# A reordered opening of a fused retention, rational feed-forward and mixture-of-experts kernel

## What was changed

Six edits, all in the opening and the first group. TensorE runs four matmuls on the zeroed state, whose result nobody reads, before the first scores, and six more after them. GpSimd's two weight subtractions wait for the third state. In VectorE's list, the fourth chunk of x and the subtractions of x come before the fourth state. The bias and modality loads are issued from ScalarE's queue at the start, with a semaphore of their own. The bias is computed right after the first mask instead of in the last steps of the first group. Two pieces of w_in are rounded and subtracted before the first group's steps, so that steps 0 and 1 take the last two pieces and steps 2 and 3 take none.

```diff
+        BIAS_IN = 16 * 2
 # SyncE
-            sp.dma_start(mod_bias_sb[:] ..., mod_bias ...).then_inc(const_late_in, 16)
-            sp.dma_start(modality_sb[:], modality ...).then_inc(const_late_in, 16)
 # TensorE
+            def keep_clock(n):
+                still = state[:].rearrange("d p e -> d (p e)")
+                for _ in range(n):
+                    nc.tensor.matmul(banks_of(0, GC - 1)[0][:, 0:PAIRS * D], still[:, 0:P], still, start=True, stop=True)
+
+            pe.wait_ge(zeroed, 1)
+            keep_clock(4)
             pe.wait_ge(opened_all, 1)
-            for piece, c in ((scores, 0), (scores, 1), (output, 0), (scores, 2), (output, 1), (scores, 3), (output, 2),
+            scores(0, 0)
+            keep_clock(6)
+            for piece, c in ((scores, 1), (output, 0), (scores, 2), (output, 1), (scores, 3), (output, 2),
                              (output, 3)):
                 piece(0, c)
             pe.wait_ge(x1_copied, opened(GC))
             pe.wait_ge(state_ready, opened(GC))
             for f in range(LAG):
                 mm1(0, f)
 # ScalarE
+            act.dma_start(modality_sb[:], modality ...).then_inc(bias_in, 16)
+            act.dma_start(mod_bias_sb[:] ..., mod_bias ...).then_inc(bias_in, 16)
             split_win(0)
...
             split_wout(0)
             split_wout(1)
+            split_win(WCH // 2)
+            split_win(WCH // 2 + 1)
...
-                    if first and f < WCH // 2:
-                        split_win(WCH // 2 + f)
+                    if first and f < WCH // 2 - 2:
+                        split_win(WCH // 2 + 2 + f)
 # GpSimd
             for c in range(GC):
                 scale_chunk(0, c)
+            pool.wait_ge(state_ready, opened(GC - 1))
             for i in range(2):
                 split_win_low(pool, i, win_lo_pool)
 # VectorE
             mask(0, 0)
+            bias_start()          # now waits for bias_in
+            for m in range(NM):
+                bias_of(m)
             mask(0, 1)
...
             copy_x1(0, 2)
+            copy_x1(0, 3)
             split_win_low(dve, 2, win_lo_dve)
-            update_state(0, 3)
-            copy_x1(0, 3)
             split_win_low(dve, 3, win_lo_dve)
             split_x1(0)
+            update_state(0, 3)
             split_wout_low(dve, 0)
             split_wout_low(dve, 1)
+            split_win_low(dve, WCH // 2, win_lo_dve)
+            split_win_low(dve, WCH // 2 + 1, win_lo_dve)
...
-                    if first and f < WCH // 2:
-                        split_win_low(dve, WCH // 2 + f, win_lo_dve)
+                    if first and f < WCH // 2 - 2:
+                        split_win_low(dve, WCH // 2 + 2 + f, win_lo_dve)
...
-                    if first and f == FT - 6:
-                        bias_start()
-                    if first and f - (FT - 5) in range(NM):
-                        bias_of(f - (FT - 5))
```

More of the change, by code:

```diff
@@ L188, in rational_moe_kernel @@
         const_late_in = sem("const_late_in")
+        bias_in = sem("bias_in")
         rat_in = sem("rat_in")
@@ L367, in rational_moe_kernel @@
         RAT_IN = 16 * 2
-        CONST_LATE_IN = 16 * 4
+        CONST_LATE_IN = 16 * 2
+        BIAS_IN = 16 * 2
         router_slot = {6 * c + 1 + n: (n, c) for c in range(GC) for n in range(2)}
@@ L450, in _ @@
             sp.dma_start(cst[:, later], const[:, later]).then_inc(const_late_in, 16)
-            sp.dma_start(mod_bias_sb[:].rearrange("p m e -> p (m e)"),
-                         mod_bias.rearrange("(o m) e -> o (m e)", o=1).to_broadcast([P, NM * E])).then_inc(const_late_in, 16)
             sp.dma_start(wg[:], w_gate.rearrange("(k p) e -> p k e", p=P)).then_inc(const_late_in, 16)
-            sp.dma_start(modality_sb[:], modality.bitcast(I32).rearrange("p (t w) -> p t w", w=2))\
-                .then_inc(const_late_in, 16)
             def load_next(b, c):
@@ L802, in nothing @@
                 pass
+            act.dma_start(modality_sb[:], modality.bitcast(I32).rearrange("p (t w) -> p t w", w=2)).then_inc(bias_in, 16)
+            act.dma_start(mod_bias_sb[:].rearrange("p m e -> p (m e)"),
+                          mod_bias.rearrange("(o m) e -> o (m e)", o=1).to_broadcast([P, NM * E])).then_inc(bias_in, 16)
             split_win(0)
@@ L1095, in nothing @@
                 pass
[L1097 to L1108, removed]
-            update_state(0, 3)
-            copy_x1(0, 3)
[L1111 to L1114, removed]
             def bias_start():
-                dve.wait_ge(const_late_in, CONST_LATE_IN)
+                dve.wait_ge(bias_in, BIAS_IN)
                 nc.vector.memset(bias_sb[:], 0.0).then_inc(bias_step, 1)
@@ L1130, in bias_of @@
                 nc.vector.tensor_tensor(bias_sb[:], bias_sb[:], bias_term[:], ALU.add).then_inc(bias_step, 1)
+            mask(0, 0)
+            bias_start()
+            for m in range(NM):
+                bias_of(m)
+            mask(0, 1)
+            update_state(0, 0)
+            dve.wait_ge(ydecay_in, 16)
+            copy_x1(0, 0)
+            mask(0, 2)
+            update_state(0, 1)
+            copy_x1(0, 1)
+            mask(0, 3)
+            update_state(0, 2)
+            copy_x1(0, 2)
+            copy_x1(0, 3)
+            split_win_low(dve, 2, win_lo_dve)
+            split_win_low(dve, 3, win_lo_dve)
+            split_x1(0)
+            update_state(0, 3)
+            split_wout_low(dve, 0)
+            split_wout_low(dve, 1)
+            split_win_low(dve, WCH // 2, win_lo_dve)
+            split_win_low(dve, WCH // 2 + 1, win_lo_dve)
             for f in range(LAG - 1):
```

## What the kernel has to compute

```python
# retention: per head, decayed running state, 4 x 768 tokens, 8 heads of 64
state = gamma * state + k_t v_t^T ;  y_t = scale * q_t @ state
x = y laid out as [3072, 512]
# rational feed-forward, d_ff = 2048
h = x @ w_in
g = (a0 + a1*h + a2*h^2 + a3*h^3) / (1 + |b0|*|h| + |b1|*h^2 + 1e-6)
x = g @ w_out
# mixture of 8 experts, best expert per token
logits = x @ w_gate + modality_bias[modality_id]
out = gate * (relu(x @ w1[e]) @ w2[e])
```

## Baseline

| | |
|---|---|
| median of 3 runs | 1082.74 us (1082.28 to 1083.5) |
| profiled execution: its time, its span | 1081.88 us, 1080.1 us |
| busy: TensorE, VectorE, ScalarE, GpSimd | 96%, 66%, 50%, 64% of the span |
| 50 to 60 us: TensorE, VectorE, GpSimd busy | 6.20, 9.97, 9.92 of 10 us |
| 80 to 90 us: the same | 10.00, 9.90, 9.92 of 10 us |
| 110 to 120 us: the same | 10.00, 9.97, 8.97 of 10 us |
| 130 to 150 us: the same | 15.31, 19.79, 11.30 of 20 us |
| 170 to 190 us: the same | 20.00, 15.70, 19.24 of 20 us |

### Profiler output for the unedited kernel

How to read it: one execution, slowest core, us unless ns; L and a number is a source line. 1 busy time by engine, 2 the same in 40 slices (tenths; PEclk the granted TensorE clock), 3 DMA queues, 4 the chain that set the end, 5 groups by cost and what they waited for, 6 DMA issues and landing times.

```text
span 1080.1 us, 19462 instructions
## 1 busy us (share of the span) xinstructions
PE 1033.2 (96%) x5938; PEld 844.4 (78%) x5939; DVE 707.9 (66%) x741; ACT 536.3 (50%) x850; POOL 692.0 (64%) x505
## 2 busy tenths in 40 slices
PE   6889899999999999999999999789999999999995
PEld 5667678888888888888888887668888888888884
DVE  5899997778778877888788775652433424344221
ACT  2666576557655765576548666242433424334211
POOL 3789779877987898789878999243414334244111
PEclk9999989999999999999999999789999999999998
DMA  9512111121112111211111004244505153350100
GB/s 343 190 40 79 39 39 40 40 79 40 39 39 78 39 39 39 78 39 39 39 39 39 1 1 175 101 143 159 196 24 194 40 180 106 128 194 29 41 28 17
DMA packets 29816, 87.18 MB, mean 81 GB/s; under 512 B 4300, under 2 KB 4428, under 8 KB 27216
## 3 DMA queue, kind: packets, MB, share of 16 engines
q1 hardware_dynamic: 21440, 67.81, 17.7%
q0 software_dynamic: 4880, 12.59, 3.5%
q10 hardware_dynamic: 3456, 6.29, 1.6%
HBM read 76.19 MB, written 13.89 MB: 83 GB/s over the span
## 4 chain that ended last, share of the span: by engine, by line
PE 84%; DVE 7%; POOL 3%; ACT 2%; issue 2%; DMA 1%; SPq 0%; ACTq 0%; DVEq 0%; POOLq 0%
PE bank L547 21%; PE bank L680 15%; PE bank L702 15%; PE bank L557 14%; PE bank L561 7%; DVE work L1074 3%; PE bank L689 2%; PE bank L485 2%; PE bank L516 2%; PE bank L586 1%; PE bank L664 1%; PE bank L512 1%; PE bank L524 1%; POOL work L926 1%; DVE work L1084 1%
## 5 line engine op out<-in xcount | busy, mean ns | idle before, releaser
L1074 DVE RECIPROCAL work<-work 128x256 f32<-128x256 f32 x192 | 328.5, 1731 | 45.7 <-POOL work L926 45.6
L926 POOL TENSOR_TENSOR work<-work 128x512 f32<-128x512 f32 x96 | 143.6, 1496 | 61.2 <-ACT work L760 61.0
L557 PE MATMUL bank<-wout_hi,g_hi 128*128 128x512 f32 x384 | 156.0, 406 | 1.0 <-issue 1.0
L985 POOL DMA_INDIRECT out<-e_y_sb,slot_token x29 | 29.6, 1019 | 193.5 <-ACT e_y_sb L878 192.4
L557 PE MATMUL bank<-wout_lo,g_hi 128*128 128x512 f32 x384 | 150.9, 393 | 0.0
L938 POOL TENSOR_TENSOR g_lo<-work,g_hi 128x512 fp32r<-128x512 f32 x96 | 128.8, 1342 | 23.4 <-ACT g_hi L775 23.4
L775 ACT CAST g_hi<-work 128x512 fp32r<-128x512 f32 x96 | 59.9, 624 | 159.0 <-DVE work L1084 159.0
L931 POOL TENSOR_TENSOR work<-work 128x512 f32<-128x512 f32 x96 | 131.6, 1371 | 7.8 <-ACT work L768 6.7
L934 POOL TENSOR_TENSOR work<-work 128x512 f32<-128x512 f32 x96 | 130.3, 1357 | 7.5
L680 PE MATMUL bank<-w_parts,x_hi 128*128 x464 | 124.0, 400 | 2.9 <-DVE x_lo L1262 2.9
L702 PE MATMUL bank<-w_parts,h_hi 128*128 x464 | 118.3, 397 | 2.2 <-DVE h_lo L1269 2.2
(11 more groups left out here) (144 smaller groups left out, 1705.5 us busy)
## 6 DMA issues: line engine op xcount, KB each, us to landing
raw<-in_moe_w SPq DMA_DIRECT2D x16, 2048.0 KB, 9.2
att<-in_heads SPq DMA_DIRECT2D x20, 1024.0 KB, 4.8
x_scratch<-tile_rows ACTq DMA_DIRECT2D x24, 256.0 KB, 2.2
win_raw<-in_moe_w_in SPq DMA_DIRECT2D x8, 512.0 KB, 12.7
wout_raw<-in_moe_w_out SPq DMA_DIRECT2D x8, 512.0 KB, 14.8
first_att<-in_heads SPq DMA_DIRECT2D x6, 512.0 KB, 8.9
att<-in_heads SPq DMA_DIRECT2D x2, 512.0 KB, 5.2
rows<-x_scratch,slot_token POOLq DMA_INDIRECT x32, 3.4
```

What stands on the lines that cost most here:

```text
L557: nc.tensor.matmul(acc[c][:], g_hi[:, f % 2, c * P:(c + 1) * P], wt[:, f, :], start=(f == 0 and n == 0), stop=False)
L926: nc.gpsimd.tensor_tensor(h_den[:, s], h_den[:, s], h_q2[:, s], ALU.add).then_inc(den_ready, 1)
L1074: nc.vector.reciprocal(den, den).then_inc(recip_done, 1)
```

## On the chip

About level: a run takes 0.34% less time than it did.

The changed kernel takes 1079.63 us in the median of 7 runs (1075.72 to 1080.17), the kernel before 1082.28 us in 7 runs beside it (1079.49 to 1083.89): the medians lie 2.65 us apart. The ratio on record is 0.9966, 95% interval 0.9954 to 0.9979; it is not the quotient of these two medians, which would be 0.9976. It stands for a gain of 3.7 us (0.0034 x 1082.28), and its interval for 2.3 to 5.0 us.

What follows compares the result with a forecast made beforehand. Loads and retention were taken to set the pace to about 28 us, VectorE to about 137 us, with TensorE losing time at two places, then TensorE; 7.1 + 0.4 = 7.5 us gained gave 1075.2 us, range 1072.0 to 1079.0.

Steps and rivals of the forecast that it cites:

- The forecast term: Change of group, second group's first projection: TensorE's 4.69 us wait and 2.44 us of slow matmuls should go, 7.1 us.
- The bias loads: Opening: landing late, they would hold VectorE, delay the first projection by 10 us, end at 1085.5 us; chance of slower 0.06.
- The term for the start: Opening, up to the first projection: only 0.4 us gained, as TensorE still waits for the fourth state.
- The 2 us from GpSimd: Opening, third state's second step, drawn out to 2.49 us: delaying GpSimd's subtractions should give 2 us back.
- VectorE's lead of 7.7 us: Change of group: without the bias term and two weight pieces, VectorE is some 7.7 us earlier, more than TensorE's wait.
- The warm matmuls: Opening: warm matmuls should give perhaps 1 to 2 us more, beside the 2 us from GpSimd.

## Afterwards

### Why the prediction was right in direction and half wrong in size

Forecast was 1075.2 us, 7.5 us faster, in a range of 1072.0 to 1079.0; measured was 1079.63 us, just above the range: 3.7 us faster by the ratio, 2.65 by the medians. The gain came from moving the router's bias, worth 6.9 us alone; the wait for the fourth state, which the new order makes late, gave back about 2.8 us of it.

**The main cause of the gain was named rightly.** The router's bias stood in VectorE's list ahead of the tile rows that the second group's first projection needs. With only the bias and its loads moved to the opening, the kernel before took 1076.04 us, 0.9936 of its time; with the whole change except that move it took 1.0030 of it. The forecast term, a wait of 4.69 us and 2.44 us of slow matmuls behind it, together 7.1 us, was right: the changed kernel shows neither. Most of it came from the bias: with the bias moved alone the wait fell to 0.60 us, and the projection took 3.08 us instead of 5.16. The bias loads did not land late, and the eight bias instructions fit into 3.0 us (7.98 to 10.95 us) ahead of the second mask.

**The term for the start had the wrong sign.** I had counted 0.4 us gained there. I saw that TensorE waits for the fourth state and that the change puts this state behind six subtractions, but let the gains elsewhere cancel it. The first projection in fact starts 2.24 us later, at 30.60 instead of 28.36 us, and takes 5.47 us instead of 4.51, since TensorE's clock stayed at its lower level longer (granted clock 0.50 from 30 to 35 us, against 0.84 before). That is 3.2 us at its end. With the wait for the state moved behind the first projections, the changed kernel took 1076.83 us (0.9938) instead of 1079.63: this one wait, through the new order, costs about 2.8 us.

**The 2 us from GpSimd were not to be had.** The third state did get shorter (2.49 to 0.48 us), but GpSimd's two subtractions then ran beside VectorE's two, which took 4.74 us together where two took 2.4 before (1.21 each). Without the line that holds GpSimd back the time was 0.9963 of before, with it 0.9966.

**The two early weight pieces were counted into VectorE's lead of 7.7 us and brought nothing.** Alone they gave 0.9992 (0.9975 to 1.0008). The second piece had cost 1.15 us and not 1.82. VectorE was 99% busy or more in that group, but from 60 us on TensorE was nearly as full (9.66 us or more of every 10), and a VectorE set free by 3 us waits for TensorE's outputs (2.1 us in that run). What the pieces are worth beside the moved bias was not tried; the traces leave about 1 us for them, the 0.60 us of waiting and 0.36 us of slow matmuls that stayed with the bias moved alone and are gone in the changed kernel.

**The warm matmuls** did bring the opening's retention forward, as forecast; without them the fourth chunk was copied 1.95 us later. The time shows little of it: without them the kernel took 0.9977 of the time before, with them 0.9966, and the intervals overlap. Nor did they work in every execution: in the profile with the wait for the state moved, the first scores took 2.08 us behind them, and the fourth chunk was copied at 23.09 us instead of 21.57.

**A new wait took part of the gain.** At 158 us TensorE now waits 1.13 us for ScalarE's copy of the transposed rows, where the kernel before did not wait. ScalarE comes to that copy late because issuing three stores of rows ahead of it took 2.64 us. Timelines of ScalarE's queue and of TensorE in the changed kernel, then of ScalarE's queue in the kernel before:

```profile
153.17 2.64 ACTq L802 DMA_DIRECT2D x_scratch<-tile_rows  x3
...
158.36 1.06 PE L584 MATMUL bank<-wg,probs 128*128 128x8 f32 x8 [1.13 <-ACT probs L806]
```

```profile
157.00 1.79 ACTq L794 DMA_DIRECT2D x_scratch<-tile_rows  x3
```

The wait (0.83 to 1.30 us, behind 2.34 to 2.81 us of issuing) stands in the profiles of all four kernels that run the ten matmuls on zeros, and in none of the four without them (1.52 to 1.80 us of issuing). With one profile of each kernel this is no proof, and what links the two is open. The sum from the profiles is 7.1 - 3.2 - 1.1 = 2.8 us; the step after that wait starts 3.0 us earlier (159.41 against 162.40). The lead is still 3.0 us at 549 us; the routing and expert stages behind take 0.9 us of it back in these two executions, whose spans differ by 2.1 us. The medians differ by 2.65 us, and the ratio says 3.7.

### What to carry to other kernels

When an instruction is moved down an in-order list, look up what waits for it on other engines, and price the list between at its contended durations: here one state update behind six subtractions gave back about 2.8 of the 6.9 us that another move had gained. Put small independent work where its engine waits for loads; its price there can be a fraction of what it costs in a busy stretch, and what matters is what stands behind it. An engine that is 99% busy is not alone the limit when another is nearly full beside it: here only the work close ahead of the awaited result was worth moving.

### What the runs showed of the hardware

Small VectorE instructions got long beside a busy GpSimd. These are the first bias term's three steps on VectorE's timeline in the kernel before, and GpSimd's timeline at the same time:

```profile
126.21 1.28 DVE L1123 TENSOR_SCALAR is_modality<-modality_f 128x24 f32<-128x24 f32 x1
127.52 1.48 DVE L1126 TENSOR_TENSOR bias_term<-is_modality,mod_bias_sb 128x192 f32<-128x192 f32 x1
129.03 1.33 DVE L1130 TENSOR_TENSOR bias_sb<-bias_sb,bias_term 128x192 f32<-128x192 f32 x1
```

```profile
126.16 1.30 POOL L926 TENSOR_TENSOR work<-work 128x512 f32<-128x512 f32 x1 [0.95 <-ACT work L760]
127.50 1.29 POOL L931 TENSOR_TENSOR work<-work 128x512 f32<-128x512 f32 x1
128.87 1.29 POOL L934 TENSOR_TENSOR work<-work 128x512 f32<-128x512 f32 x1
```

And the first two of these steps in the opening of the changed kernel, on VectorE's timeline:

```profile
8.27 0.18 DVE L1118 TENSOR_SCALAR is_modality<-modality_f 128x24 f32<-128x24 f32 x1
8.48 0.36 DVE L1121 TENSOR_TENSOR bias_term<-is_modality,mod_bias_sb 128x192 f32<-128x192 f32 x1
```

One comparison of 24 elements in each partition took 1.28 us in the first group and 0.18 us in the opening. Each of the three long steps ended within about 0.2 us of the GpSimd instruction that ran beside it. The second modality's steps, at 135.85 us with GpSimd idle, took 0.11, 0.36 and 0.36 us. The first bias term's three steps, 4.1 us before, would be 0.9 us by the short ones (0.18 + 0.36 + 0.36); in the opening of the changed kernel they took 1.7 us, since the third lasted 1.08 us, again beside a GpSimd instruction. The Trainium skill, SBUF — State Buffer, "SBUF: two separate sides", says that a VectorE instruction with two SBUF inputs and a GpSimd instruction that reads SBUF lock each other out for a whole instruction. The comparison has one such input and was stretched as well, so that two inputs are not the only case here. For two inputs the traces agree: the third state's step, 0.48 us alone, lasted 2.49 and 2.42 us while a GpSimd subtraction of 2.4 us ran, and in the changed kernel two subtractions on each engine, 2.4 and 4.7 us without the other's, ended at 27.2 us, 6.7 us after the first began (20.50 us), near the sum of 7.1 us.

TensorE's granted clock in 5 us stretches, in the changed kernel and then in the kernel before (stretch; length; busy us and count of TensorE, of its weight loads, VectorE, ScalarE and GpSimd; granted clock; share of the DMA engines; GB/s):

```profile
25.00:30.00 5.00, 0.00 (x0) 0.00 (x0) 4.98 (x6) 3.93 (x4) 1.15 (x1) 0.60 1.03 417
30.00:35.00 5.00, 4.40 (x10) 3.47 (x11) 4.99 (x5) 0.00 (x0) 0.00 (x0) 0.50 1.02 393
```

```profile
25.00:30.00 5.00, 1.64 (x4) 1.38 (x5) 4.96 (x9) 2.94 (x5) 0.00 (x0) 0.82 1.02 412
30.00:35.00 5.00, 5.00 (x20) 3.97 (x20) 3.26 (x4) 2.35 (x5) 0.25 (x1) 0.84 1.03 389
```

After 9.1 us without matmuls it stood at 0.50, its lower level of 1.2 GHz, through the next stretch; before, with a wait of 3.5 us, the same two stretches had 0.82 and 0.84. So a late start can be paid a second time in slow matmuls, here by 1.0 us (5.47 - 4.51). It was not paid in full each time: with the bias computed late, the same wait of 9.1 us was followed by a granted clock of 0.60 from 30 to 35 us and a projection of 4.61 us.
